# Attention, mixture of experts and channel mix in one kernel: the order of TensorE's work at two seams

**Profiler page.** How to read it: one execution, slowest core, us unless ns; L and a number is a source line. 1 busy time by engine, 2 the same in 40 slices (tenths; PEclk the granted TensorE clock), 3 DMA queues, 4 the chain that set the end, 5 groups by cost and what they waited for, 6 DMA issues and landing times.

```text
span 751.6 us, 12345 instructions
## 1 busy us (share of the span) xinstructions
PE 701.7 (93%) x4864; PEld 452.8 (60%) x4864; DVE 387.7 (52%) x773; ACT 321.9 (43%) x804; POOL 147.5 (20%) x179
## 2 busy tenths in 40 slices
PE   6986899899998999989999999989999899998998
PEld 6974555566655664556655666556664566555654
DVE  6996775455743855428365557544664322452200
ACT  2445335541455135562335424654235623464330
POOL 6753510034101501005210251001610010000000
PEclk9998999999999999989999999999999999999999
DMA  9994400002500070000520026000000000000000
GB/s 257 319 324 118 142 1 2 1 1 75 173 2 1 23 226 1 2 1 1 160 88 0 2 63 186 1 0 2 26 7 0 1 23 11 0 1 1 32 0 32
DMA packets 36921, 43.36 MB, mean 58 GB/s; under 512 B 2560, under 2 KB 27264, under 8 KB 36608
## 3 DMA queue, kind: packets, MB, share of 16 engines
q1 hardware_dynamic: 36864, 42.57, 19.0%
HBM read 37.84 MB, written 4.72 MB: 57 GB/s over the span
## 4 chain that ended last, share of the span: by engine, by line
PE 80%; ACT 8%; DVE 6%; issue 4%; DMA 1%; SPq 0%; ACTq 0%; DVEq 0%
PE bank L876 71%; PE bank L880 4%; ACT shared L431 3%; PE bank L1037 3%; PE bank L1033 2%; ACT L496 1%; ACT act_sb L408 1%; ACT k_sb L413 1%; DVE idec L622 1%; ACT shared L422 1%; DVE dec L613 1%; DVE nmax L649 1%; DMA w_sb<-in_wT 1%; DVE att L682 1%; DVE shared L662 1%
## 5 line engine op out<-in xcount | busy, mean ns | idle before, releaser
L876 PE MATMUL bank<-xk_sb,wk_sb 128*128 128x384 f32 x384 | 138.5, 500 | 4.1 <-ACT act_sb L408 4.1
L876 PE MATMUL bank<-wv_sb,k_sb 128*128 128x384 f32 x384 | 141.7, 503 | 0.0
L649 DVE TENSOR_REDUCE nmax<-bank 128x1 f32<-128x128 f32 (+5 forms) x96 | 55.5, 620 | 111.9 <-PE bank L876 111.8
L876 PEld LDWEIGHTS bank<-xk_sb,wk_sb 128*128 128x128 f32 x384 | 68.4, 189 | 50.8 <-ACT act_sb L408 8.4
L876 PEld LDWEIGHTS bank<-wv_sb,k_sb 128*128 128x128 f32 x384 | 68.3, 192 | 39.3 <-issue 4.7
L422 ACT ACTIVATE shared<-bank,nmax 128x128 f32<-128x128 f32 (+5 forms) x96 | 60.0, 629 | 49.8 <-DVE nmax L649 49.6
L357 POOL TENSOR_TENSOR state<-state,carry 112x512 f32<-112x512 f32 x20 | 24.8, 1242 | 283.8 <-DVE state L701 160.0
L880 PE MATMUL bank<-ident,shared 128*128 128x128 f32 x336 | 49.5, 279 | 20.6 <-ACT shared L431 10.4
L408 ACT ACTIVATE act_sb<-bank 128x384 f32<-128x384 f32 x64 | 31.4, 491 | 76.3 <-PE bank L876 76.3
L876 PE MATMUL bank<-xT_sb,wqk_sb 128*128 128x384 f32 (+1 forms) x240 | 63.9, 423 | 0.0
L880 PEld LDWEIGHTS bank<-ident,shared 128*128 128x128 f32 x336 | 37.5, 141 | 43.4 <-ACT shared L431 14.6
(11 more groups left out here) (91 smaller groups left out, 996.4 us busy)
## 6 DMA issues: line engine op xcount, KB each, us to landing
rk_sb<-in_rk SPq DMA_DIRECT2D x24, 384.0 KB, 6.9
v_sb<-in_v SPq DMA_DIRECT2D x24, 256.0 KB, 7.3
w_sb<-in_wT SPq DMA_DIRECT2D x24, 227.5 KB, 5.3
r_sb<-in_rT SPq DMA_DIRECT2D x24, 224.0 KB, 5.1
k_sb<-in_kT SPq DMA_DIRECT2D x24, 224.0 KB, 6.3
out<-out_sb SPq DMA_DIRECT2D x24, 192.0 KB, 1.9
wk_sb<-in_w_k SPq DMA_DIRECT2D x1, 1536.0 KB, 12.5
wv_sb<-in_w_v SPq DMA_DIRECT2D x1, 1536.0 KB, 17.0
```

The costliest lines, as they stand in the source:

```text
L649: d.tensor_reduce(nmax[:, n:n + 1], scores(h, i, e)[:, 0:w], axis=AX.X, op=ALU.max, negate=True).then_inc(max_ready, 1)
L876: return nc.tensor.matmul(out, lhsT, rhs, start=start, stop=stop)
```

**Timings so far.**

| | before |
|---|---|
| device time, median of 3 runs | 750.51 us (748.94 to 752.11) |
| profiled execution, its own time | 753.36 us |
| its span | 751.6 us |
| granted TensorE clock, mean | 0.984 of full |
| PE (TensorE matmul) busy | 701.7 us, 93% |
| PEld (weight loads, beside PE) busy | 452.8 us, 60% |
| DVE (VectorE) busy | 387.7 us, 52% |
| ACT (ScalarE) busy | 321.9 us, 43% |
| POOL (GpSimd) busy | 147.5 us, 20% |
| chain that ended last | PE 80%, ACT 8%, DVE 6%, issue 4% |

**Task.**

```python
# linear attention: B, H, S, D = 4, 8, 768, 48
for t in range(S):
    cur = np.einsum('bhd,bhe->bhde', u[None] * kt, vt)
    y[:, :, t] = np.einsum('bhd,bhde->bhe', rt, state + cur)
    state = wt[:, :, :, None] * state + np.einsum('bhd,bhe->bhde', kt, vt)

# experts: S = 768, D = 384, E = 4, Hd = 64, top 2
logits = x @ w_gate
for e in range(E):
    q, k, v = x @ wq[e], x @ wk[e], x @ wv[e]
    scores = np.where(causal, -1e9, scale * (q @ k.transpose(0, 2, 1)))
    a = np.exp(scores - scores.max(-1, keepdims=True))
    a /= a.sum(-1, keepdims=True) + 1e-09
    out += (gate weight of e, or 0) * (a @ v @ wo[e])

# channel mix: d_ff = 1024
xk = mu_k * x + (1.0 - mu_k) * x_prev
xr = mu_r * x + (1.0 - mu_r) * x_prev
k = np.maximum(xk @ w_k, 0.0)
v = k * k @ w_v
return sigmoid(xr @ w_r) * v
```

**Patch.** Two things are moved on TensorE. Of the eight first-layer groups, step 0 of the attention held two (0 and 1), and steps 1 to 6 one each (2 to 7). Now steps 0 to 5 hold one each (0 to 5), and step 6 holds two: group 6 ahead of its output product and group 7 behind it. Group 1 thus comes behind the scores of step 1. ScalarE's ReLUs and squares follow the same table.

In step 0 of the linear stage the order was: wait for the last copy of the attention's transposes, transposed keys, second-layer part 0, scores, part 1. Now it is: scores, part 0, the wait, transposed keys, part 1. The later steps of the stage keep their order.

```diff
-    groups = {0: ((0,), (1,)), 1: ((), (2,)), 2: ((), (3,)), 3: ((), (4,)), 4: ((), (5,)), 5: ((), (6,)), 6: ((), (7,))}[i]
+    groups = {0: ((0,), ()), 1: ((1,), ()), 2: ((), (2,)), 3: ((), (3,)), 4: ((), (4,)), 5: ((), (5,)), 6: ((6,), (7,))}[i]
     return tuple([q for g in place for q in range(KT * g, KT * (g + 1))] for place in groups)
...
                 updates = s < HC and n % NC < NC - 1
-                if updates:
-                    if s == 0:
-                        pe.wait_ge(pt_ready, parts_until(h, 0))
+                if s == 0:
+                    linear_scores(n)
+                    mixes(0)
+                    pe.wait_ge(pt_ready, parts_until(h, 0))
                     keys_by_token(n)
-                mixes(0)
-                if s < HC:
-                    linear_scores(n)
+                else:
+                    if updates:
+                        keys_by_token(n)
+                    mixes(0)
+                    if s < HC:
+                        linear_scores(n)
                 mixes(1)
                 if updates:
                     update(n)
```

**Predicted.** TensorE was taken to bound the kernel, busy 93% of the span; covered waits of about 4, 6 and 5 us sum to 15 us, giving 735.5 us, range 730.5 to 740.5.

**Outcome.** New time over old: 0.9739, so faster.

The changed kernel took 731.05 us (median of 4 runs, 728.97 to 734.33) against 751.31 us for the kernel before in the same session: a ratio of 0.9739, 95% interval 0.9703 to 0.9775. Fourteen later runs of the kernel before had a median of 750.02 us (747.57 to 753.86).

What follows compares the result with a forecast made beforehand.

Steps and rivals of the forecast that it cites:

- a sum of 15 us of covered waits: Waits covered by the new order: about 4 us at attention start, 6 us in step 6, 5 us in the linear stage.
- the three sizes: Forecast gains: about 4 us at the start of attention, 6 us in step 6, 5 us at the linear stage's start.
- The start of the attention: Seven halves: second first-layer group's wait for the first's ReLU, 4.1 us, covered by step 1's scores; about 4 us gained.
- The odd halves' wait for the scaled probabilities: First transposes in odd halves, one group earlier: their wait of 0.72 us should stay near 0.6.
- The output product in step 6: Product waits for the transposes' copy, 7.5 us including six short earlier waits; group 6, over 2 us, covers the rest: 6 us.
- The linear stage: Its start, six times: key transposes' 6.5 us wait for the copy, filled by scores and second-layer work; 5 us gained.
- only 1 of 1.5 us would come back: Linear stage start, even halves: key copy held behind ScalarE's diagonals until 419.83 us, so about 1 of 1.5 us returns.
- VectorE gave nothing back: Linear stage: VectorE, nearly full, finishes masks over 1 us before TensorE needs them; little given back expected.
- The mis-sized step of the sum: Only TensorE's idle time can move, so the waits that the new order covers are added up: 15 us.
- The clock: After one odd transition's waits the clock stood at 0.50 some 5 us; shorter waits may remove such stretches, up to 4 us.

**Why the prediction was right, and where its sizes were off.**

The forecast was 735.5 us, between 730.5 and 740.5, from a sum of 15 us of covered waits; 731.05 us was measured, close to the lower bound. The mechanism was right and the three sizes were nearly so: the stages gained 16.9 us where 15 us were forecast. The median fell by 19 to 20 us; the 2 to 3 us beyond the stages are not pinned down, and the sum can claim nothing of them.

In what follows a half is 384 tokens. Each round of the kernel has the attention of one half (its steps are numbered from 0), filled with eight groups of matmuls of the channel mix, and then the linear stage of the next half. The transition is the seam between the two.

**The main cause.** TensorE has the same work and waits less: independent work now stands in each of three places where it used to wait for ScalarE: between the first two groups, ahead of the output product of step 6, and ahead of the transposed keys of the linear stage, whose wait for ScalarE's copy went from 6.5 us in all to nothing. Cut into stages, the attention of a half fell from 43.79 to 42.17 us (odd halves, four of them) and from 29.24 to 27.42 us (even, three), and the linear stage from 29.59 to 28.78 us and from 29.37 to 28.54 us (three each): 16.9 us at an unchanged clock. With the new spread of the groups alone the kernel took 738.55 us, with the new linear stage alone 744.39 us, against 750.02 us before; their gains of 11.5 and 5.6 us add up to 17.1 us, and stage by stage each of the two has its own part of the 16.9 us and none of the other's, so neither seam takes from the other.

**The start of the attention: 4 us forecast, about 5 measured.** The forecast was that the wait of the second group for the ReLU of the first (4.1 us over seven halves) would go. It went. From the first scores to the first transposes the odd half 3 took 10.13 us with three groups before and 7.32 us with two after; a group takes 2.09 us, so 0.72 us was gained for an idle time of 0.6 us. The odd halves' wait for the scaled probabilities, forecast near 0.6 us, is 0.72 us in both kernels. VectorE takes the maxima of step 1's scores before it scales the probabilities of step 0, and those scores moved up together with the transposes.

**The output product in step 6: 6 us forecast, about 7 measured.** The forecast was that a group of over 2 us ahead of the product covers its wait for the copied transposes. That is the rest of the attention's gain, 0.9 us in an odd and 1.1 us in an even half. It hangs on where the groups stand, not on how many a step holds: with groups 6 and 7 both behind the product the kernel took 743.66 us and the attention was back at 43.77 and 29.24 us, its lengths before, with the product's wait of 1.09 us and a wait of 0.58 us between the groups. With both ahead of the product the even attention took 28.22 us, 0.8 us above the changed kernel: the price of adjacency alone. In an odd half that price was 0.04 us (42.21 against 42.17 us), since a later wait for ScalarE shrank from 1.01 to 0.24 us.

**The linear stage: 5 us forecast, 4.9 measured.** The forecast said that in even halves only 1 of 1.5 us would come back, since the key copy stands behind ScalarE's diagonals (scaled identity blocks that it writes for the scores). It was 0.83 us, and 0.81 us in odd halves, whose wait had been 0.68 us; the two misses cancel in the sum. The changed kernel showed the update of an even half waiting 0.66 us for that copy, and with the copy moved ahead of the diagonals the even stage fell from 28.54 to 27.65 us and the kernel to 727.57 us. VectorE gave nothing back, as forecast: no wait of TensorE for its masks shows in either trace.

**The mis-sized step of the sum.** Each term was put at the idle time of its waits, and that is not their whole price. Of the kernel before, one wait of the start, one of the product in an odd and one in an even half, and that of an even half's transposed keys:

```profile
289.75 2.20 PE L876 MATMUL bank<-xk_sb,wk_sb 128*128 128x384 f32 x6 [0.60 <-ACT act_sb L408]
...
323.99 1.53 PE L876 MATMUL bank<-shared,val 128*64 128x128 f32 x24 [0.68 <-ACT shared L431]
...
411.98 0.88 PE L876 MATMUL bank<-shared,val 128*64 128x128 f32 x12 [1.09 <-ACT shared L431]
...
417.14 0.60 PE L880 MATMUL bank<-ident,k_sb 112*128 112x112 f32 x4 [1.50 <-ACT shared L431]
```

Fourteen waits in the attention had 10.1 us of idle time (0.60 and 0.68 us in each odd half, 0.58 and 1.09 us in each even one) and gave 11.9 us, so 0.13 us each on top. That is a mean of unequal parts: 0.12 us at the start of an odd half, but 0.22 us at the product of an odd half and about 0.02 us at that of an even one. The likely reason is a lost overlap. In an unbroken stream a matmul group begins before the modelled end of the one ahead: here a group starts at 393.88 us, ahead of the end at 393.96 us of the transposes that began at 393.14 us, and the product after it at 396.02 us, ahead of 396.08 us. In the first-layer group of half 4's step 1 the overlap is 0.16 us. At a wait there is no such overlap.

```profile
374.94 2.20 PE L876 MATMUL bank<-xk_sb,wk_sb 128*128 128x384 f32 x6
376.98 0.38 PE L880 MATMUL bank<-ident,shared 128*128 128x128 f32 x2
...
393.14 0.82 PE L880 MATMUL bank<-ident,shared 128*128 128x128 f32 x6
...
393.88 2.20 PE L876 MATMUL bank<-xk_sb,wk_sb 128*128 128x384 f32 x6
...
396.02 0.88 PE L876 MATMUL bank<-shared,val 128*64 128x128 f32 x12
```

In these lines of the changed kernel's timeline (start, length) each group begins before start plus length of the one ahead: 376.98 us against 377.14 us in the first pair. The Trainium skill ("TensorE: Matmul & The Clock Gate", "Step-by-step: what each phase is for") says that the drain of one matmul overlaps the fill of the next; the lines agree in kind, with 0.06 to 0.16 us. These ends are modelled, though, and no run separates this reason from another, a weight load that the wait lays bare; the trace records the first weight load and its matmul at one start both behind the wait (289.75 us in the kernel before) and without it (280.61 us in the changed one). So the 0.13 us is measured, and its cause is not shown.

**The clock: up to 4 us forecast, and it is not what made the kernel faster.** In the two executions compared first, stretches at the lower level (1.2 of 2.4 GHz, granted clock 0.50) had cost the kernel before 1.6 us behind half 1 and 3.3 us behind half 3, and the changed kernel had none there. The one behind half 3 lasted 6.8 us, from 331.8 to 338.6 us, where the forecast read some 5 us from one window. But the kernel before, profiled again, had none either (29.59 and 29.58 us), and with the new groups alone half 1 had one (32.84 us) and half 3 none (29.58 us). The mean clock scatters from 0.980 to 0.991 over the executions of the kernel before and from 0.984 to 0.995 over those of the changed one. The medians differ by 19 to 20 us, of which the stages show 16.9 us; the other 2 to 3 us lie within the spread of both kernels (747.57 to 754.48 and 728.97 to 734.33 us) and are not pinned down.

Two readings of the clock, both in kernels with the old order of the linear stage, over windows of 4 us (length, busy time of PE, PEld, DVE, ACT, POOL, PEclk). With the new groups alone, transition 1 and then transition 3 of the same execution:

```profile
146.40:150.40 4.00, 2.32 (x14) 1.16 (x11) 0.00 (x0) 3.74 (x11) 0.00 (x0) 0.92 0.00 0
150.40:154.40 4.00, 4.00 (x20) 2.89 (x20) 1.34 (x2) 3.72 (x13) 0.00 (x0) 0.50 0.00 0
...
325.00:329.00 4.00, 2.32 (x15) 1.30 (x15) 0.00 (x0) 3.74 (x11) 0.00 (x0) 1.00 0.00 0
329.00:333.00 4.00, 4.00 (x31) 3.07 (x32) 1.94 (x4) 3.69 (x13) 0.00 (x0) 1.00 0.02 4
```

TensorE did the same in both, 2.32 us of work in 4 us, and the clock fell once. Whether the shorter waits make such falls rarer stays open: the lower level showed behind 3 of 9 odd halves in the three profiles with the old order and behind none of 15 in the five profiles with the new order, which is suggestive and no more.

**What to carry to other kernels.**

Where the busiest engine works through a fixed list, look for places where it stands behind a short answer of another engine (here 0.6 to 1.5 us for a ReLU or a copy out of PSUM), and put independent work of at least that length between the request and its use. Keep two groups that share a bank apart: as neighbours they cost 0.7 to 0.8 us wherever no later wait took up the loss. Count each such wait at its idle time and a little more (here 0.13 us in the mean), and check what the engine that answers has in its own queue ahead of the next answer, because the wait may turn up there again. Compare stages between fixed events, not only totals: equal stages agreed within 0.03 us here, while the totals of one kernel scattered by up to 7 us.

**What the runs showed of the hardware.**

The low-clock stretches behind a transition came and went between executions of one kernel with the same instructions, and between two halves of one execution with the same busy time ahead of them (2.32 us of 4 us); one cost 1.6 us, two cost 3.3 us each. What brings them on is not shown. The Trainium skill ("TensorE: Matmul & The Clock Gate", "A second HAM failure mode: psum-queue depth-cycling") tells of a kernel in which short idles of TensorE between groups of matmuls came often enough to make its clock swing between its two levels. The traces agree in that only short waits, of at most 1.01 us, stood ahead of the three falls. But the same waits were mostly followed by the full clock, in 6 of 9 odd transitions, and so were the longer ones of the even halves (up to 1.50 us) in all 9.
